# A fused attention, Fourier and MLP kernel: first loads, first folds and first transposes moved into the stage ahead

**Trace summary.** One profiled execution on the slowest core, in us unless ns is written; L12 is line 12 of the kernel. 1 busy time (PEld: TensorE's weight loads), 2 busy tenths in 40 slices (PEclk: granted clock), 3 DMA queues, 4 the chain that ended last, 5 costly groups with the idle time before them and its releaser, 6 DMA issues. The chain is left out here.

```text
span 1030.1 us, 48528 instructions
## 1 busy us (share of the span) xinstructions
PE 972.4 (94%) x21467; PEld 918.6 (89%) x21468; DVE 526.8 (51%) x942; ACT 349.3 (34%) x753; POOL 294.5 (29%) x329
## 2 busy tenths in 40 slices
PE   6899999999999769998999999999999999999995
PEld 4788888888988658888999999999989999999995
DVE  4577777777777427765333344444842223322330
ACT  3456555555655413332121222222232112211220
POOL 6465555556555505902500000005600000000000
PEclk9999999999999978999999999999999999999998
DMA  7255566655565344401100000003100000000000
GB/s 245 97 161 187 181 199 207 206 184 186 191 192 183 120 148 157 137 1 47 44 1 0 0 0 0 0 0 91 50 1 20 16 4 19 19 19 0 19 19 19
DMA packets 50277, 86.75 MB, mean 84 GB/s; under 512 B 6002, under 2 KB 29810, under 8 KB 50226
## 3 DMA queue, kind: packets, MB, share of 16 engines
q1 hardware_dynamic: 48514, 81.96, 25.0%
q0 software_dynamic: 816, 3.60, 1.1%
q10 hardware_dynamic: 896, 0.56, 0.2%
HBM read 70.37 MB, written 7.86 MB: 76 GB/s over the span
## 5 line engine op out<-in xcount | busy, mean ns | idle before, releaser
L1301 ACT ACTIVATE d_h_hi<-d_bank 128x384 fp32r<-128x384 f32 x96 | 47.2, 492 | 196.7 <-PE d_bank L1381 196.7
L1336 DVE SCALAR_TENSOR_TENSOR d_h_lo<-d_bank,d_h_hi 128x384 fp32r<-128x384 f32 x96 | 53.5, 557 | 75.1 <-ACT d_h_hi L1301 75.1
L1395 PE MATMUL d_bank<-w_hi,d_h_lo 128*128 128x320 f32 x288 | 89.0, 309 | 0.0
L1395 PE MATMUL d_bank<-w_hi,d_h_hi 128*128 128x320 f32 x288 | 89.0, 309 | 0.0
L1395 PE MATMUL d_bank<-w_lo,d_h_hi 128*128 128x320 f32 x288 | 88.9, 309 | 0.0
L1301 ACT ACTIVATE c_h_hi<-c_bank 128x384 fp32r<-128x384 f32 x80 | 37.5, 490 | 142.6 <-PE c_bank L1381 142.6
L799 POOL CAST w_hi<-stage 128x320 fp32r<-128x320 f32 (+1 forms) x40 | 20.5, 554 | 208.9 <-DMA stage<-in_moe_w_ch 208.9
L1395 PE MATMUL c_bank<-w_hi,c_h_hi 128*128 128x320 f32 x240 | 74.8, 312 | 0.0
L1395 PE MATMUL c_bank<-w_hi,c_h_lo 128*128 128x320 f32 x240 | 74.1, 309 | 0.0
L1395 PE MATMUL c_bank<-w_lo,c_h_hi 128*128 128x320 f32 x240 | 74.1, 309 | 0.0
L1348 DVE TENSOR_TENSOR d_o<-d_bank,u_all 128x320 f32<-128x320 f32 x24 | 11.8, 491 | 111.0 <-PE d_bank L1395 111.0
(11 more groups left out here) (227 smaller groups left out, 2749.1 us busy)
## 6 DMA issues: line engine op xcount, KB each, us to landing
e_raw<-in_e SPq DMA_DIRECT2D x72, 256.0 KB, 4.4
r_raw<-in_c SPq DMA_DIRECT2D x24, 768.0 KB, 4.4
tok<-tok_of SPq DMA_DIRECT2D x24, 320.0 KB, 5.3
e_raw<-in_e SPq DMA_DIRECT2D x24, 260.5 KB, 4.1
va<-in_c SPq DMA_DIRECT2D x24, 160.0 KB, 5.2
vb<-in_c SPq DMA_DIRECT2D x24, 160.0 KB, 5.2
attention_out<-yout SPq DMA_DIRECT2D x92, 40.0 KB, 3.5
stage<-in_moe_w_ch POOLq DMA_DIRECT2D x4, 640.0 KB, 6.9
```

The costliest lines, as they stand in the source:

```text
L1301: nc.scalar.activation(h_hi[:, m, :], bank[m % 4][:, 0:TW], ACT.Relu).then_inc(h_hi_done, 1)
L1336: nc.vector.scalar_tensor_tensor(h_lo[:, m, :], bank[m % 4][:, 0:TW], 0.0, h_hi[:, m, :].bitcast(F32), ALU.max, ALU.subtract).then_inc(h_l ...
L1395: last = nc.tensor.matmul(bank[4 + t % 2][:, 0:E], lhs, rhs, start=(m == 0 and i == 0), stop=(m == NM - 1 and i == 2))
```

**Starting point.**

- time, median of 3 (lowest, highest): 1036.53 us (1033.55, 1037.1)
- profiled execution, its own time: 1031.99 us
- span of the profile: 1030.1 us
- TensorE matmul busy: 972.4 us, 94%
- VectorE busy: 526.8 us, 51%
- ScalarE busy: 349.3 us, 34%
- GpSimd busy: 294.5 us, 29%
- mean granted TensorE clock: 0.986

**Reference program.**

```python
def _attn_ref(r, k, v, w, a, b):
    for t in range(S):
        y[:, :, t] = np.einsum('bhd,bhde->bhe', rt, state)
        Sa = np.einsum('bhde,bhe->bhd', state, at)
        state_decay = state * wt[:, :, None, :] - np.einsum('bhd,bhe->bhde', Sa, bt)
        state = state_decay + np.einsum('bhd,bhe->bhde', vt, kt)

def _moe_ref(x, w_ch1, w_ch2):
    u = x + np.real(np.fft.fft(np.fft.fft(x, axis=1), axis=2))
    un = (u - np.mean(u, axis=-1, keepdims=True)) / np.sqrt(var + 1e-06)
    return u + np.maximum(un @ w_ch1, 0.0) @ w_ch2

def _moe2_ref(x, w_tok1, w_tok2, w_ch1, w_ch2):
    u = x + (np.maximum(x.transpose(0, 2, 1) @ w_tok1, 0.0) @ w_tok2).transpose(0, 2, 1)
    return u + np.maximum(u @ w_ch1, 0.0) @ w_ch2
```

**Patch.**

1. The loads of sequences 0 and 1 for the Fourier stage, which were issued together at the last group, are issued in parts: the lower half at group 12, the first and second thirds of the upper half at groups 16 and 20, and the last third at group 23. Each part waits only for the stores of its rows.
2. VectorE makes sum and difference of two thirds of sequence 0, and their rests, after its `ru` step of group 23; ScalarE makes their heads. The last third is folded at the attention's end, its first head is made there too, and the other pieces at the start of the Fourier stage.
3. The last store of the attention for two of the sequences moves from ScalarE's queue to GpSimd's.
4. TensorE's Fourier program is no longer a hardware loop over 4 sequences but written out. The first product 0 of the next sequence is placed ahead of the last two flips; `q` 2 comes before `p` 2.
5. The transposes, heads and rests of block 0 of MLP "c" are made in the Fourier stage (ahead of TensorE's last two flips), those of MLP "d" at the end of the token stage, with ScalarE copying the rows. The heads and rests of sequence 0 for the token stage are made at the end of MLP "c", the rests on GpSimd.
6. Buffers are shared so that all this fits (`Rows`).

```diff
 def store(eng, n, b, signal=None): ...
             if name == "store":
                 if n == NG - 1:
                     sp.wait_ge(stored[0], NSTORE * NG // 2)
-                    following.load_halves(sp, 0)
-                    following.load_halves(sp, 1)
+                    for b in (0, 1):
+                        following.load_second(sp, b, 2)
                 sp.wait_ge(done["y"], n + 1)
+                if n in (12, 16, 20):
+                    sp.wait_ge(stored[0], NSTORE * n // 2)
+                    for b in (0, 1):
+                        if n == 12:
+                            following.load_lower(sp, b)
+                        else:
+                            following.load_second(sp, b, n // 4 - 4)
...
         early.split_tables(gp)
+        gp.wait_ge(done["y"], NG)
+        store(gp, NG - 1, 1, following.rest_stored)
...
-        for n in (NG - 2, NG - 1):
-            act.wait_ge(done["y"], n + 1)
-            store(act, n, 1)
-        early.fold_head(act, 0, 0)
+        act.wait_ge(done["y"], NG - 1)
+        store(act, NG - 2, 1)
+        for eo in (0, 1):
+            early.first_head(act, False, eo)
+        early.first_head(act, True, 0)
...
+                if name == "ru" and n == NG - 1:
+                    early.first_fold(dve, False)
+                    for eo in (0, 1):
+                        early.first_rest(dve, False, eo)
...
-        early.first_folds(dve)
+        early.first_fold(dve, True)
...
+                if b == B - 1:
+                    for f in range(3):
+                        start.head(act, f, bank[START_BANKS[f]])
...
+                    if b == B - 1 and (name, t) == ("q", HT - 1):
+                        for f in range(3):
+                            start.rest(dve, f, bank[START_BANKS[f]])
...
-            with pe.Fori(0, B) as b:
-                main(b)
+            first(0, (0,))
+            for b in range(B):
+                first(b, range(1, N1))
+                if b == 0:
+                    pe.wait_ge(tab_lo, MATS)
+                second(b, SECOND[:-2])
+                if b < B - 1:
+                    first(b + 1, (0,))
+                else:
+                    pe.wait_ge(added, NA * b + NA + add_count("p", 1))
+                    for f in range(3):
+                        start.turn(pe, f, bank[START_BANKS[f]])
+                second(b, SECOND[-2:])
...
+class Start:
+    def turn(self, pe, f, bank):
+        f0, m = KF[f]
+        pe.wait_ge(self.z_ready, 1)
+        for t in range(TB):
+            last = self.nc.tensor.transpose(bank[0:m, t * P:t * P + P], self.z[:, 0, t, f0:f0 + m], self.ident[:, :])
+        last.then_inc(self.t_filled, 1)
+    def head(self, act, f, bank):
+        act.wait_ge(self.t_filled, f + 1)
+        rows, dst = (P, self.zt.hi[:, f, :]) if f < 2 else (KR, self.zt.last[0:KR, :])
+        self.nc.scalar.copy(dst, bank[0:rows, 0:TW]).then_inc(self.t_hi, 1)
+    def rest(self, dve, f, bank): ...
...
 # mlp: loop
-            for part in range(5):
-                pre(part, 0, 0)
             with eng.Fori(0, NBLK // 2) as j:
...
 # mlp "c": GpSimd, ScalarE
+                if last_work:
+                    gp.wait_ge(h_filled, NM * NBLK)
+                    last_work.rests(gp)
...
+            if last_work:
+                act.wait_ge(y_done, 3 * TB)
+                last_work.heads(act)
...
 # token_mix: ScalarE, VectorE, TensorE, behind their loops
+            act.wait_ge(y_done, 2 * NI)
+            nc.scalar.copy(start.z[:, 0, :, :], u[:, 0:TB, :]).then_inc(start.z_ready, 1)
+            for f in range(3):
+                start.head(act, f, bank[START_BANKS[f]])
...
+            for f in range(3):
+                start.rest(dve, f, bank[START_BANKS[f]])
...
+            pe.wait_ge(y_done, NI * B + 1)
+            for f in range(3):
+                start.turn(pe, f, bank[START_BANKS[f]])
```

More of the change, by code:

```diff
@@ L919, in split_tables, with count @@
                                          ALU.subtract).then_inc(self.tok_lo_done, 1)
[L921 to L925, removed]
-        for eo in (0, 1):
-            self.fold_halves(eo, self.given.u[:, 0:self.HT, :], self.given.second[:, 0, :, :])
+    def count(self, b, eo):
+        return 2 * b + eo + 3
@@ new lines, in piece, with fold @@
+    def piece(self, last):
+        return slice(self.HT - 1, self.HT) if last else slice(0, self.HT - 1)
+    def fold(self, dve, b, eo):
+        given = self.given
+        dve.wait_ge(given.landed[b % 2], 48 + 32 * (b // 2))
+        if b < 2:
+            dve.wait_ge(given.last_in[b], 16)
+        dve.wait_ge(self.fold_lo_done, self.count(b - 1, 1))
+        self.nc.vector.tensor_tensor(self.fold_[:, eo, :, :], given.u[:, NI * b:NI * b + self.HT, :], given.second[:, b % 2, :, :],
+                                     (ALU.add, ALU.subtract)[eo]).then_inc(self.folded, 1)
@@ L929, in fold_head, with first_rest @@
+    def first_rest(self, dve, last, eo):
+        t = self.piece(last)
+        dve.wait_ge(self.fold_hi_done, 2 * last + eo + 1)
+        self.nc.vector.tensor_tensor(self.fold_lo[:, eo, t, :], self.fold_[:, eo, t, :], self.fold_hi[:, eo, t, :].bitcast(F32),
+                                     ALU.subtract).then_inc(self.fold_lo_done, 1)
     def fold_head(self, act, b, eo):
-        act.wait_ge(self.folded, 2 * b + eo + 1)
-        self.nc.scalar.copy(self.fold_hi[:, eo, :, :], self.fold[:, eo, :, :]).then_inc(self.fold_hi_done, 1)
+        act.wait_ge(self.folded, self.count(b, eo))
+        self.nc.scalar.copy(self.fold_hi[:, eo, :, :], self.fold_[:, eo, :, :]).then_inc(self.fold_hi_done, 1)
@@ L1047, in _ @@
         def _(dve):
[L1048 to L1051, removed]
             def batch(b):
@@ L1065, in batch @@
                     if b < B - 1 and n in (0, 2):
-                        fold(b + 1, n // 2)
+                        early.fold(dve, b + 1, n // 2)
                     if b == B - 1 and n == 0:
@@ L1102, in _ @@
             for eo in (0, 1):
-                early.fold_rest(dve, 0, eo)
+                early.first_rest(dve, True, eo)
             for n, (raw, hi, lo, rows) in enumerate(table_pieces()):
@@ L1111, in _, with first @@
         def _(pe):
-            def main(b):
-                for n in range(N1):
+            def first(b, ns):
+                for n in ns:
                     eo, f, cnt, c = first_stage(n)
@@ L1123, in main @@
                     if f == 0:
-                        pe.wait_ge(fold_hi_done, 2 * b + eo + 1)
+                        pe.wait_ge(fold_hi_done, early.count(b, eo))
                     out = bank[n % 4][0:m, 0:2 * cnt]
@@ L1132, in main, with second @@
                         if f == 0 and k == len(parts):
-                            pe.wait_ge(fold_lo_done, 2 * b + eo + 1)
+                            pe.wait_ge(fold_lo_done, early.count(b, eo))
                         last = nc.tensor.matmul(out, lhs, rhs, start=(k == 0), stop=(k == 3 * HT - 1))
-                    last.then_inc(filled, 1)
-                pe.wait_ge(tab_lo, MATS)
+                    last.then_inc(filled_first, 1)
+            def second(b, units):
                 base = NA * b + NA
-                for name, t, n_bank in SECOND:
+                for name, t, n_bank in units:
                     if name == "flip":
@@ L1285, in pre @@
             def pre(part, k, par):
-                if part == 0 and norm and not isinstance(k, int):
+                if part == 0 and norm:
                     norm.root(act, k)
@@ L1308, in tiles @@
             def tiles(k):
-                return u[:, 0:TB, :] if isinstance(k, int) else u[:, bass.ds(TB * k, TB), :]
+                return u[:, bass.ds(TB * k, TB), :]
             def pre(part, k, par):
-                if part == 0 and not isinstance(k, int):
+                if part == 0:
                     dve.wait_ge(t_filled, 3 * k)
                 if norm and part < 2:
[L1315 to L1320, removed]
+                    rows = [u[:, bass.ds(TB * k + t, 1), :].rearrange("p a e -> p (a e)") for t in range(TB)]
+                    if part == 0:
+                        norm.statistics(dve, k, rows)
+                    else:
+                        norm.scale(dve, k, par, rows)
                 elif part == 1:
@@ L1398, in _, with __init__, heads, rests @@
             loop(pe, pre, main)
-def token_mix(nc, u, w, stage, next_jobs):
+class TokenRows:
+    def __init__(self, nc, sb, sem, u):
+        self.nc, self.u = nc, u
+        self.x_hi, self.x_lo = sb("t_x0_hi", [P, NI, E], F32R), sb("t_x0_lo", [P, NI, E], F32R)
+        self.xh_done, self.xl_done = sem("t_xh_done"), sem("t_xl_done")
+    def heads(self, act):
+        for t in range(NI):
+            self.nc.scalar.copy(self.x_hi[:, t, :], self.u[:, t, :]).then_inc(self.xh_done, 1)
+    def rests(self, gp):
+        for t in range(NI):
+            gp.wait_ge(self.xh_done, t + 1)
```

(3 more changed lines are left out.)

129 lines of the change are left out of this document (83 added, 46 removed).

**Predicted.** TensorE, busy for 94% of the span, was taken to bound the kernel; closing holes between stages summed to 13.4 us off 1036.5, with up to 1 us against it in the attention. Predicted 1023.5 us, range 1018 to 1029.

**After the run.** New time over old: 0.9954, so close to no change.

| | before | changed |
|---|---|---|
| median, lowest to highest (14 runs each) | 1032.6 us, 1029.13 to 1037.1 | 1028.82 us, 1023.22 to 1033.01 |
| ratio to the kernel before, 95% interval | | 0.9954 [0.9932, 0.9976] |
| profiled execution, its own time | 1031.99 us | 1030.51 us |
| span | 1030.1 us | 1028.5 us |

The change makes the kernel 0.46% faster by the ratio, 4.7 us, with the interval from 0.24% to 0.68%; the two medians alone differ by 3.8 us.

The account below looks back on a forecast made before the run.

Parts of the forecast that it names:

- the hole between attention and Fourier stage: Between last attention output and first Fourier product: early loads and folds bring that product to about 382, gaining 5.4 us.
- The attention: Attention's last groups: up to 1 us lost fitting VectorE's 3 us of folds and rests into a 3 us idle stretch.
- the strongest way to a slower kernel: Early loads and folds hold up attention queues at groups 12, 16, 20, 23, some 4 us each: 1040 us; slower 0.02.
- The clock behind the hole: Fourier stage's start: with hardly any hole TensorE's granted clock should hold, gaining 2.5 us.
- the written-out program: TensorE's Fourier program: waits for the differences before the flips and the loop's turns go, gaining 1.6 us.
- The token stage: Token stage's start: its 1.9 us wait for rests goes whole, 2.0 us gained with what follows.
- MLP c: First MLP: its transposes move, but VectorE's three rests delay the preceding block's end; about 1.0 us gained.
- MLP d: Last MLP's start: waits of 2.0 and 0.9 us go only in part, about 0.9 us gained.

**Why the prediction was right in direction and wrong in size.**

The forecast was 13 us off 1036.5, to 1023.5 us in a range of 1018 to 1029. The changed kernel measured 1028.82 us, at the range's very edge, and that is luck: the kernel before, over 14 runs, has a median of 1032.6 and not the 1036.5 of its first three, and the measured ratio applied to 1036.5 gives 1031.8 us, outside the range. The gain is 4.7 us (ratio 0.9954), 0.46%, a little over a third of the forecast, and so the 0.93 that I gave to a gain of over 0.5% went to the wrong class. The main cause of the small gain: the hole between attention and Fourier stage closed by 4.3 us, and the loads that closed it slowed the attention by 3.7 us on the mean. The second cause: what the Fourier stage gained at its start, it waited for late rows of its third sequence.

- **The hole between attention and Fourier stage, 5.4 us forecast.** Right in mechanism. From the last output to the first Fourier product it went from 8.6 to 4.3 us, so 4.3 us. I put the first product at 382 us, 2.6 us behind the last output rows; it came 3.8 us behind them.
- **The attention, "up to 1 us" for VectorE's folds.** This is the step that failed most. I asked what the early work costs VectorE and never what the early loads cost the queues. Each group's inputs were already waited for (1.8 us idle ahead of the scan at that group); two loads of 480 KB issued ahead of them made that 4.0 us, and the seven traces with loads so placed take 279.7 us from output 0 to output 20, against 276.0 in the three without early loads. I did name this as the strongest way to a slower kernel, some 4 us at each of four groups, but left it out of the sum instead of counting it as a sure smaller term. With the loads moved to the stretch of each group in which the DMA engines are empty, the same stretch took 276.3 us and the kernel 1025.98 (ratio 0.9929). With all loads and folds back at the end the kernel took 1030.04 us (0.9974, beside 0.996 for the changed kernel), so the early loads and folds as placed were worth 0.14%, less than the runs can tell.
- **The clock behind the hole, 2.5 us forecast, and the written-out program, 1.6 us.** The clock's gain exists at the stage's start: the load for the third sequence, issued when VectorE has the first difference of the first sequence, goes out 14.6 us after the first Fourier product in the changed kernel and 16.5 and 16.7 us in two kernels that have the change but a low clock there, 1.9 to 2.1 us for the 2.5 forecast. But the whole stage gained only 1.7 us, because it now wants the third sequence's rows before they are there; the two kernels with the low clock take 82.5 and 82.9 us for it, the changed one 82.8. What I left out is when those rows land. Their load landed 11.8 us after its issue (5.1 in the kernel before), behind a transfer of 127 rows that runs at 21 to 26 GB/s, a sixteenth of what the engines reach together. VectorE waited 4.5 us for it, TensorE 2.0. With each such load divided in 112 and 15 rows the wait went, the stage took 80.7 us instead of 82.8 (before the change 84.5, and that without the transposes which now stand in it), and the kernel 1022.2 us (ratio 0.9909). The same edit on the kernel before gave 0.9995: the slow transfer cost nothing until the stage ahead of it got faster. With TensorE's loop put back the time stayed (0.9958) and the stage took 82.9 us, so as the kernel stands the written-out program brings nothing of its 1.6 us; what it would bring beside divided loads was not tried.
- **The token stage, 2.0 us forecast.** Mis-sized: 0.95 us. TensorE's wait went from 1.9 to 1.1 us and no further, and it is 1.1 us in all twelve traces with the change. I counted the whole wait. That the rest is what ending one block and starting the next costs is my reading; no run took it apart.
- **MLP c, 1.0 us forecast.** Nothing that can be told at equal clock (between 0.2 lost and 0.1 gained): the transposes moved into the stage ahead fill what they free. With the move undone the kernel took 1027.47 us (0.9953), the same.
- **MLP d, 0.9 us forecast.** Right as to the work: 0.7 us with the clock low in both kernels and 1.2 with it high in both. But the first pair of traces shows a loss of 0.35 us, since the clock had fallen to its lower level (1.2 GHz) in the changed one, and was at its upper one (2.4 GHz) in the kernel before. My theory that the move itself causes the fall did not hold in that form: with the preparation put back the clock fell too, while in the kernel before, with the same waits of 2.0 and 0.9 us, it held. Over all traces the clock fell at 13 of 16 such borders, in which TensorE does nothing for 2.2 to 2.6 us, and at none of 6 at which unused products filled all but 1.0 to 1.1 us; the kernel with such products at both borders and the loads in the idle stretch took 1023.37 us (0.9893 [0.9866, 0.9919]), against 1025.98 (0.9929 [0.9912, 0.9946]) without the products in another group of runs. Where the clock held, the next stage got to its second products about 1 to 1.6 us sooner.

What stays open: how the last three groups of the attention come to take anything from 42.5 to 44.6 us, and what makes the clock fall or hold: it held at 3 of the 16 borders, and fell at 3 of 6 at which the MLP prepares its own first block. None falling of six against 13 of sixteen makes the fillers' effect likely, not certain.

All repairs together (loads in the idle stretch, fillers at the borders, transfers of 127 rows divided in the loads and in the output's stores) gave 1013.58 us, ratio 0.9824 [0.9811, 0.9837]. Of that, 5.7 us come from the output's stores, which have nothing to do with the change: behind the last product one store of 127 rows ran alone at 20 to 28 GB/s for most of some 7 us.

**What to carry to other kernels.**

A transfer that is moved off one path is put on another: before an early load is called free, look at which transfer comes behind it in the queue and whether anybody waits for that, and place the load where the row of DMA tenths shows zeros. When a change makes a stage start or run faster, look up for each later input when it lands and when it will now be wanted; here rows that had landed 2.7 us before they were wanted brought a wait of 4.5 us when the stage got 3.0 us ahead. And where all the DMA engines together move a sixteenth of what they can, look for a transfer whose number of rows does not divide over the engines, as the 127 here.

**What the runs showed of the hardware that I had not expected.**

- A load or store of 127 rows of 1,280 bytes moves at 21 to 28 GB/s, and divided in 112 and 15 rows at the rate of the others (up to 439 GB/s for all engines together). The queue behind it suffers too: a load of 480 KB issued behind it landed after 11.8 us, with the divided loads after 6.4, and SyncE needed 14 us to issue eight loads instead of 5.45 for ten. The Trainium skill, "DMA: Bandwidth & Descriptors", section "Why a DMA increments its semaphore by 16 and not by 1", gives the rule for it, and 127 as an example; these runs agree.
- The granted clock fell to its lower level at 13 of 16 borders at which TensorE, busy until then, did nothing for 2.2 to 2.6 us, and at 3 of 6 at which its transposes stood between two waits of 1.3 and 0.9 or 2.0 and 0.9 us: equal waits, different outcome. A fall cost about 1 to 1.6 us at the start of the next stage.
- The same kernel's runs lie 10 us apart, and in the changed kernel those with the mean granted clock at 0.988 to 0.991 are among the shortest (1023.2 to 1026.1), those at 0.980 to 0.982 the longest (1031.0 to 1033.0).
